# Attention inside a fused attention and FFN kernel: two units in each slot instead of one

## What was changed

Units 2 to 23 are handled in pairs. Scores of both units of a pair stand in one step, their key transposes two steps later as a stage `keys` of their own, their outputs and state sums two steps after that, and the transposes of the outputs another two steps later: four slots every eight steps. The scans and the scaling keep a step each; those of units 2 and 3 move to steps 0 to 5. Scores of a pair take four banks: both `a_ps`, `t_ps`, and the bank of the hidden product `h_ps` that is free in that step; the next first product into that bank waits for the first mask. Keys and queries get four buffers, masked scores, turned keys and outputs two each, the kept last products four. The loads of units 2 and 3 move among those of the weights. The diff is cut: the changes of `att_of`, `turn_bank`, the counts in `update_state` and `outputs`, and the smaller DMA scratch that makes room are left out.

```diff
@@ -35,19 +35,25 @@
 G32_RING, G_RING = 2, 3
 RAW_FIRST, RAW_SECOND = 11, 4
 EARLY = 4
+QK_RING, KEPT_RING = 4, 4
 
 SEG = CHUNK + 1
 SCAN = PAIRS * SEG
 
 
 PLAN = {}
-for _n in range(1, N1):
-    for _j in range(SIZES[_n]):
-        _u, _turn = STARTS[_n] + _j, FT * (_n - 1) + 12 - 4 * (SIZES[_n] - 1 - _j)
-        for _stage, _lag in (("prod", 5), ("inv", 4), ("scale", 3), ("scores", 2), ("mix", 1), ("turn", 0)):
-            PLAN.setdefault(_turn - _lag, []).append((_stage, _u))
-ORDER = ("turn", "scores", "prod", "inv", "scale", "mix")
-FIRST_PLAN = [("scores", 0), ("scores", 1), ("outputs", 0), ("sums", 0), ("outputs", 1), ("turn", 0), ("sums", 1), ("turn", 1)]
+SCORED_AT = {}
+PIECES = ((("prod", 13), ("inv", 12), ("scale", 11)), (("prod", 9), ("inv", 8), ("scale", 7)))
+FIRST_PIECES = ((("prod", 12), ("inv", 11), ("scale", 10)), (("prod", 9), ("inv", 8), ("scale", 7)))
+for _p in range(1, UNITS // 2):
+    _turn = 12 + 8 * (_p - 1)
+    SCORED_AT[_turn - 6] = _p
+    for _i in range(2):
+        for _stage, _lag in (("scores", 6), ("keys", 4), ("mix", 2), ("turn", 0)) + (FIRST_PIECES if _p == 1 else PIECES)[_i]:
+            PLAN.setdefault(_turn - _lag, []).append((_stage, 2 * _p + _i))
+ORDER = ("turn", "scores", "keys", "prod", "inv", "scale", "mix")
+FIRST_PLAN = [("keys", 0), ("scores", 0), ("keys", 1), ("scores", 1), ("outputs", 0), ("sums", 0), ("outputs", 1),
+              ("turn", 0), ("sums", 1), ("turn", 1)]
 WARM = 24
 FILL = {("scores", 0): 5, ("turn", 1): 4}
 
@@ -101,17 +107,17 @@
-        qk_sb = sb("qk_sb", [P, 2, 2, PAIRS, CHUNK])
+        qk_sb = sb("qk_sb", [P, QK_RING, 2, PAIRS, CHUNK])
-        p_last = sb("p_last", [P, 2, PAIRS])
-        k_tok = sb("k_tok", [P, PAIRS, ROWS])
-        att = sb("att", [P, 2, PAIRS, CHUNK])
-        o_tok = sb("o_tok", [P, D_MODEL])
+        p_last = sb("p_last", [P, KEPT_RING, PAIRS])
+        k_tok = sb("k_tok", [P, 2, PAIRS, ROWS])
+        att = sb("att", [P, 2, 2, PAIRS, CHUNK])
+        o_tok = sb("o_tok", [P, 2, D_MODEL])
...
@@ -222,8 +228,27 @@
             return u // 2 + 1
 
 
-        def scores_bank(u, e):
-            return y_ps[e] if u == 1 else a_ps[e]
+        def scores_bank(u, e, s):
+            if u < 2:
+                return (a_ps, y_ps)[u][e]
+            return a_ps[e] if u % 2 == 0 else (t_ps, h_ps[s % 2])[e]
+
+        def outputs_bank(u):
+            return (a_ps, y_ps)[u][0] if u < 2 else a_ps[u % 2]
+
+        def sums_of_pair(u):
+            half = PAIRS * HD
+            bank, at = ((a_ps, y_ps)[u][1], 0) if u < 2 else (t_ps, half * (u % 2))
+            return bank[:, at:at + half].rearrange("p (h d) -> p h d", h=PAIRS)
+
+        def scored(u, e):
+            return 2 * u + e + 1 if u < 2 else 4 * (u // 2) + (2, 0)[u % 2] + e + 1
+
+        def masked_at(u, e):
+            return 2 * u + e + 1 if u < 2 else 4 * (u // 2) + ((3, 4), (2, 1))[u % 2][e]
+
+        def pair_masked(u):
+            return 2 * u + 2 if u < 2 else 4 * (u // 2) + 4
 
 
         def h_bank(s):
...
@@ -255,10 +277,10 @@
                 sp.dma_start(by_pair(alpha_sb[0:ROWS, u % 2, 0:SCAN])[:, :, 1:SEG], decays[u]).then_inc(alpha_loaded[u % 2], 16)
 
             def load_qk(u):
-                if u >= 2:
-
-                    sp.wait_ge(outputs_done, u - 1)
-                sp.dma_start(qk_of(u)[0:ROWS], qk[u]).then_inc(qk_loaded[u % 2], 16)
+                if u >= QK_RING:
+
+                    sp.wait_ge(outputs_done, u - QK_RING + 1)
+                sp.dma_start(qk_of(u)[0:ROWS], qk[u]).then_inc(qk_loaded[u % QK_RING], 16)
 
             def load_v(u):
                 if u >= 2:
@@ -291,15 +313,17 @@
             for i in range(2):
                 load_weights(i)
             sp.dma_start(slopes[:], alpha).then_inc(slopes_loaded, 16)
-            for i in range(2, 8):
+            for i in range(2, 7):
                 load_weights(i)
             load_alpha(2)
             load_qk(2)
-            load_v(2)
-            for i in range(8, RAW_FIRST):
+            for i in range(7, 9):
                 load_weights(i)
             load_alpha(3)
             load_qk(3)
+            for i in range(9, RAW_FIRST):
+                load_weights(i)
+            load_v(2)
             load_v(3)
             for i in range(RAW_FIRST, FT):
                 load_weights(i)
...
@@ -399,15 +423,14 @@
                 if not keeps_state(u):
                     return
                 act.wait_ge(k_turned, states_before(u) + 1)
-                ge(act, state_summed, states_before(u))
-                nc.scalar.activation(k_tok[:], turn_bank(u)[:, 0:PAIRS * P].rearrange("p (h r) -> p h r", h=PAIRS)[:, :, 0:ROWS],
+                ge(act, state_summed, states_before(u - 1) if u >= 2 else 0)
+                nc.scalar.activation(k_tok[:, u % 2], turn_bank(u)[:, 0:PAIRS * P].rearrange("p (h r) -> p h r", h=PAIRS)[:, :, 0:ROWS],
                                      ACT.Copy).then_inc(k_tok_done, 1)
 
             def copy_outputs(u):
                 act.wait_ge(outputs_done, u + 1)
-                if u > 1:
-                    act.wait_ge(o_turned, u)
-                nc.scalar.activation(out_tok(u), scores_bank(u, 0)[:, 0:D_MODEL],
+                ge(act, o_turned, u - 1)
+                nc.scalar.activation(o_tok[:, u % 2], outputs_bank(u)[:, 0:D_MODEL],
                                      ACT.Copy).then_inc(o_tok_done, 1)
 
             def turn_hi(u):
...
@@ -530,24 +553,27 @@
 
             def scale_k_q(u):
                 dve.wait_ge(inv_done, u + 1)
-                dve.wait_ge(qk_loaded[u % 2], 16 * load_count(u))
+                dve.wait_ge(qk_loaded[u % QK_RING], 16 * (u // QK_RING + 1))
                 k = qk_of(u)[0:ROWS, 1]
                 nc.vector.tensor_tensor(k, k, by_pair(inv[0:ROWS])[:, :, 1:SEG], ALU.mult).then_inc(k_scaled, 1)
                 q = qk_of(u)[0:ROWS, 0]
                 nc.vector.tensor_tensor(q, q, by_pair(prod[0:ROWS])[:, :, 1:SEG], ALU.mult).then_inc(q_scaled, 1)
 
-            def mask(u):
-                for e in range(2):
-                    dve.wait_ge(scores_done, 2 * u + e + 1)
-                    if u > 1:
-                        dve.wait_ge(outputs_done, u)
-                    nc.vector.tensor_tensor(att_of(u)[:, e], scores_bank(u, e)[:, :].rearrange("p (h t) -> p h t", h=PAIRS),
-                                            causal[:].to_broadcast([P, PAIRS, CHUNK]), ALU.mult).then_inc(masked, 1)
+            def mask(u, e, s=0):
+                dve.wait_ge(scores_done, scored(u, e))
+
+                ge(dve, outputs_done, u - 1)
+                nc.vector.tensor_tensor(att_of(u)[:, e], scores_bank(u, e, s)[:, :].rearrange("p (h t) -> p h t", h=PAIRS),
+                                        causal[:].to_broadcast([P, PAIRS, CHUNK]), ALU.mult).then_inc(masked, 1)
+
+            def mask_pair(u, s):
+                for x, e in ((u + 1, 1), (u + 1, 0), (u, 0), (u, 1)):
+                    mask(x, e, s)
 
             def update_state(u):
                 if not keeps_state(u):
                     return
-                dve.wait_ge(state_summed, states_before(u) + 1)
+                dve.wait_ge(state_summed, states_before(u) + 1 if u < 2 else states_before(u - u % 2 + 2))
                 dve.wait_ge(outputs_done, u + 1)
                 dve.wait_ge(last_kept, u + 1)
                 if u >= 2:
...
@@ -661,33 +688,43 @@
 
         @block.tensor
         def _(pe):
-            def scores(u):
+            def turn_keys(u):
+                if not keeps_state(u):
+                    return
                 qk_ = qk_of(u)
                 pe.wait_ge(k_scaled, u + 1)
-                if keeps_state(u):
-                    if u >= 2:
-
-                        pe.wait_ge(x_lo_done, u)
-                    for h in range(PAIRS):
-                        last = nc.tensor.transpose(turn_bank(u)[:, h * P:h * P + ROWS], qk_[0:ROWS, 1, h], ident[0:ROWS, 0:ROWS])
-                    last.then_inc(k_turned, 1)
+                if u >= 2:
+
+                    pe.wait_ge(masked, pair_masked(u))
+                for h in range(PAIRS):
+                    last = nc.tensor.transpose(turn_bank(u)[:, h * P:h * P + ROWS], qk_[0:ROWS, 1, h], ident[0:ROWS, 0:ROWS])
+                last.then_inc(k_turned, 1)
+
+            def scores(u, s=0):
+                qk_ = qk_of(u)
                 pe.wait_ge(q_scaled, u + 1)
                 if u >= 2:
 
-                    pe.wait_ge(o_tok_done, u)
-                    ge(pe, state_done, 2 * states_before(u))
+                    pe.wait_ge(x_lo_done, u - u % 2)
+                    ge(pe, state_done, 2 * states_before(u - u % 2))
+                if u >= 2 and u % 2 == 1:
+
+                    pe.wait_ge(g_done, s + 1)
                 for h in range(PAIRS):
                     for e in range(2):
                         r = slice(ODD * e, ODD * e + HD)
```

(96 more changed lines are left out.)

## What the kernel has to compute

```python
def _attn_ref(q, k, v, alpha):
    for t in range(S):
        state = alpha[:, :, t, :, None] * state + np.einsum('bhd,bhe->bhde', k[:, :, t], v[:, :, t])
        y[:, :, t] = np.einsum('bhd,bhde->bhe', q[:, :, t], state)
...
def _moe_ref(x, w_in, w_out, alpha):
    h = x @ w_in
    g = np.maximum(h, 0.0) + alpha * np.minimum(h, 0.0)
    return g @ w_out
...
def _moe2_ref(x, w_in, w_out):
    h = x @ w_in
    g = np.where(h >= 1.0, h, np.where(h <= -1.0, 0.0, (h + 1.0) ** 2 / 4.0))
    return g @ w_out
```

## Baseline

| | |
|---|---|
| time, median of 3 runs | 908.63 us (908.45 to 908.67) |
| profiled execution | 908.45 us, span 906.6 us |
| TensorE matmul busy | 897.6 us (99%) |
| VectorE busy | 445.6 us (49%) |
| ScalarE busy | 300.3 us (33%) |
| GpSimd busy | 301.8 us (33%) |
| chain that ended last | 96% TensorE, 2% VectorE |
| granted TensorE clock | full in every stretch |
| DMA | 39.44 MB, mean 44 GB/s |

### Profiler output for the unedited kernel

How to read it: one execution, slowest core, us unless ns; L and a number is a source line. 1 busy time by engine, 2 the same in 40 slices (tenths; PEclk the granted TensorE clock), 3 DMA queues, 4 the chain that set the end, 5 groups by cost and what they waited for, 6 DMA issues and landing times.

```text
span 906.6 us, 14263 instructions
## 1 busy us (share of the span) xinstructions
PE 897.6 (99%) x5754; PEld 755.4 (83%) x5754; DVE 445.6 (49%) x614; ACT 300.3 (33%) x561; POOL 301.8 (33%) x267
## 2 busy tenths in 40 slices
PE   8999999999999999999999999999999999999998
PEld 7999988888888888888888888888888888888886
DVE  7887665555566555564245633333333333333332
ACT  4543332223223222322345532332232332332222
POOL 4333232222323232232234343243343343252322
PEclk9999999999999999999999999999999999999999
DMA  9522211112111111110123100100100100100101
GB/s 302 164 60 78 73 51 40 40 44 66 40 40 45 46 41 40 40 30 8 62 70 104 36 1 1 35 1 0 35 1 1 35 1 1 36 1 0 35 1 35
DMA packets 31984, 39.44 MB, mean 44 GB/s; under 512 B 2096, under 2 KB 25136, under 8 KB 31920
## 3 DMA queue, kind: packets, MB, share of 16 engines
q1 hardware_dynamic: 31920, 38.55, 13.9%
HBM read 33.82 MB, written 4.72 MB: 43 GB/s over the span
## 4 chain that ended last, share of the span: by engine, by line
PE 96%; DVE 2%; issue 0%; ACT 0%; DVEq 0%
PE y_ps L745 14%; PE y_ps L747 14%; PE y_ps L746 14%; PE h_ps L745 11%; PE h_ps L747 10%; PE h_ps L746 10%; PE a_ps L746 3%; PE a_ps L747 3%; PE a_ps L745 3%; PE a_ps L682 3%; PE a_ps L703 2%; PE a_ps L696 2%; PE t_ps L746 1%; PE t_ps L747 1%; PE t_ps L745 1%; PE t_ps L725 1%
## 5 line engine op out<-in xcount | busy, mean ns | idle before, releaser
L355 POOL TENSOR_TENSOR g_lo<-g,g_hi 128x512 fp32r<-128x512 f32 (+1 forms) x208 | 254.9, 1226 | 586.1 <-ACT g_hi L443 586.1
L745 PE MATMUL y_ps<-g_lo,w_hi 128*128 128x512 f32 (+1 forms) x624 | 233.3, 374 | 0.5 <-POOL g_lo L355 0.5
L747 PE MATMUL y_ps<-g_hi,w_lo 128*128 128x512 f32 (+1 forms) x624 | 232.6, 373 | 0.0
L746 PE MATMUL y_ps<-g_hi,w_hi 128*128 128x512 f32 (+1 forms) x624 | 232.5, 373 | 0.0
L436 ACT ACTIVATE g<-h_ps 128x512 f32<-128x512 f32 (+1 forms) x151 | 83.4, 552 | 328.3 <-PE h_ps L747 323.5
L588 DVE SCALAR_TENSOR_TENSOR g<-g 128x512 f32<-128x512 f32 x96 | 66.4, 692 | 227.6 <-ACT g L436 227.6
L745 PE MATMUL h_ps<-x_lo,w_hi 128*128 128x512 f32 (+1 forms) x453 | 173.2, 382 | 1.6 <-ACT w_hi L396 1.6
L747 PE MATMUL h_ps<-x_hi,w_lo 128*128 128x512 f32 (+1 forms) x453 | 166.4, 367 | 0.0
L746 PE MATMUL h_ps<-x_hi,w_hi 128*128 128x512 f32 (+1 forms) x453 | 166.4, 367 | 0.0
L745 PEld LDWEIGHTS y_ps<-g_lo,w_hi 128*128 128x128 f32 x624 | 117.4, 188 | 22.0 <-issue 0.9
L746 PEld LDWEIGHTS y_ps<-g_hi,w_hi 128*128 128x128 f32 x624 | 117.4, 188 | 20.7
(11 more groups left out here) (85 smaller groups left out, 807.9 us busy)
## 6 DMA issues: line engine op xcount, KB each, us to landing
qk_sb<-qk SPq DMA_DIRECT2D x24, 448.0 KB, 4.1
y_all<-w SPq DMA_DIRECT2D x16, 384.0 KB, 8.3
alpha_sb<-decays SPq DMA_DIRECT2D x24, 224.0 KB, 3.1
v_sb<-v SPq DMA_DIRECT2D x24, 192.0 KB, 4.2
y<-y_all SPq DMA_DIRECT2D x18, 256.0 KB, 2.6
qk_sb<-w SPq DMA_DIRECT2D x8, 384.0 KB, 3.0
alpha_sb<-w SPq DMA_DIRECT2D x4, 384.0 KB, 3.4
att<-w SPq DMA_DIRECT2D x4, 384.0 KB, 3.3
```

What stands on the lines that cost most here:

```text
L355: nc.gpsimd.tensor_tensor(g_lo[:, s % G_RING, 0:w_], g32[:, s % G32_RING, 0:w_], g_hi[:, s % G_RING, 0:w_].bitcast(F32), ALU.subtract).the ...
L745: nc.tensor.matmul(out_, wh, lo, start=start, stop=False)
L746: nc.tensor.matmul(out_, wh, hi, start=False, stop=False)
L747: last = nc.tensor.matmul(out_, wl, hi, start=False, stop=stop)
```

## Timing with the edit

New time over old: 0.9984, so close to no change.

| | before | after |
|---|---|---|
| time, median (runs) | 908.56 us (11) | 907.01 us (11) |
| lowest to highest | 908.22 to 909.13 | 905.95 to 908.57 |
| ratio after / before, 95% interval | | 0.9984 [0.9977, 0.9992] |
| profiled execution | 908.45 us, span 906.6 us | 906.43 us, span 904.7 us |
| TensorE idle for VectorE's scaled queries | 1.1 us in 2 waits | 5.1 us in 3 waits |

The kernel is 1.55 us or 0.16% faster, less than half of the 3.8 us that I forecast. The time lies inside my range of 901.8 to 908.4 us, and the outcome is the one to which I gave 0.17 (within 0.2%), not the one to which I gave 0.72 (faster). The runs also spread over 2.6 us, where those of the kernel before stay within 0.9 us.

What follows compares the result with a forecast made beforehand. TensorE, busy for 99% of the span, was taken to bound the kernel. From 908.6 us, 5.7 us of gain and 1.9 us of loss (1.5 us first block, 0.4 us masks) gave 904.8 us, range 901.8 to 908.4 us.

Steps and rivals of the forecast that it cites:

- The prediction's price for the first block: First block: pieces of units 2 and 3 moved into steps 0 to 5 delay scores; 1.5 us lost, net of replaced waits.
- The other bursts have two steps, over 8 us, to end in: VectorE and ScalarE: bursts other than the first block's and the first mask have over 8 us; no loss charged.
- TensorE's stream bounds the kernel, and fewer entries of attention into it make it shorter: TensorE, busy 99% of the span: same arithmetic, fewer changes between FFN and attention; six slots per pair of units become four.
- The gain of 5.7 us: TensorE, 11 pairs: fewer slots save 0.35 to 0.65 us each, 3.9 to 7.1 us in all, 5.7 us taken.
- The 0.35 us for fewer returns and entries: TensorE, per pair: two returns to the FFN, 0.11 us each, and the mix slot's second entry go, perhaps 0.35 us.
- the term of key transposes and scores: TensorE, per pair: both changes from key transposes to the scores' shape, about 0.16 us each, go; up to 0.3 us.
- The mask handshake: After the scores: first product waits for one mask, ending about when the second unit's 1.1 us of scores does; 0.4 us in all.

## Afterwards

### Why the prediction was wrong

The forecast was 904.8 us, measured were 907.0 us (908.6 us before). The sum was 5.7 us of gain from fewer slots against 1.5 us of loss in the first block and 0.4 us for the masks. In the profiles (906.6 and 904.7 us) the change gained about 8.7 us and lost about 6.7 us. That the time still lies inside the range of 901.8 to 908.4 us is luck: gain and loss were both forecast too small.

**The main cause: TensorE stood 2.67 us for VectorE in the first block (the first 16 FFN steps, 256 columns wide), and its clock fell behind that stall.** The prediction's price for the first block, 1.5 us net of the waits that it replaces, is the step that failed: it counted TensorE's wait and had no term for the clock. The waits up to the first pair's turn grew by 2.1 us. On top of that the granted clock went from full to half, 2.4 to 1.2 GHz (0.87, 0.50 and 0.78 of full in three stretches of 2 us), which is 1.7 us in the profiled execution and 3.4 us in the profile of a variant with a longer dip. Ten idle matmuls in the stall kept the clock full and took the time from 906.3 to 903.4 us, both with the loads of later units issued by pair. Taking the stall away instead, with the first pair's TensorE work one step later, took it from 906.3 to 902.7 us. So 3.7 us hang on the stall, and about 3.0 us of them are the clock. The filled stall and the removed one differ by only 0.7 us; without the stall, new waits of 0.82 us for a mask and 0.23 us for an activation stand in its place.

**Why the stall was longer than priced.** The pieces of the first pair were put into six steps in a row, in which VectorE needs about 2.9 us and TensorE 2.2 us. I had both numbers and did not multiply: six times 0.7 us is over 4 us of backlog, less what slack there is. TensorE stood 2.67 us for the scaling of unit 3, and another 0.74 us for a low part whose activation stood behind a scan; with the activation ahead of the scans that wait of 0.74 us went.

**What is known of the clock.** The Trainium skill, in "TensorE: Matmul & The Clock Gate", Part 1, says that the throttled state is the default and that activity lifts it; the runs agree in that useless activity in the stall kept the clock full. The length of the dip differs from execution to execution (mean clocks of 0.994 to 0.998). It does not explain the spread of the times by itself: the kernel after spread over 2.6 us, but with the loads by pair, and the dip still there, over 1.0 us.

**"The other bursts have two steps, over 8 us, to end in": wrong for VectorE in the narrow blocks, and for one transfer.** In the 256-column blocks two steps are some 4.4 us and not 8. Pair 2 waited 1.27 us and pair 4 1.16 us, 2.4 us that the sum did not have. Pair 4's wait began with decays queued behind values that waited for the pair before; it went with the loads issued by pair. Pair 2's began with VectorE idle for 1.8 us until both sums of the pair were there, followed by 3.4 us of state updates; with a scan moved into that gap it went, and the time fell from 902.7 to 901.0 us.

**TensorE's stream bounds the kernel, and fewer entries of attention into it make it shorter: right.** Eight 512-column FFN steps with two units went from 41.46 to 40.68 us. With the transposes of the two units put back into slots of their own they took 0.15 us more, with the outputs put back 0.35 us more.

**The gain of 5.7 us (0.35 to 0.65 us for a pair, 0.52 us taken) was too small.** It is 0.78 us in the wide blocks, 6.2 us for eight pairs, and about 2.5 us for the first three together, by difference. The 0.35 us for fewer returns and entries is about right, 0.38 us by the trace, but split otherwise than priced: the transposes of the outputs save 0.05 us and not 0.11 us, the outputs 0.33 us. Coming back is indeed some 0.1 us slow, behind six transposes (nine products in 2.14 us instead of 2.04) as behind three (2.16 us), but six in one slot take 0.57 us and not twice 0.24 us, so little of it is saved. A slot of outputs costs more because it also begins late: the last FFN product and the first of the outputs are 0.32 us apart, two FFN products 0.23 us. In front of the scores it is 0.31 us, while a slot of transposes begins after 0.23 us. The Trainium skill, in "TensorEngine Tiling (Array Packing)", Key Properties, says that changing the tiling mode drains TensorE; the late start in front of work on part of the array, and none in front of transposes, agrees with it. What was mis-sized is the term of key transposes and scores, at most 0.3 us and taken at about half of that: the traces give 0.37 us. No run tests this part by itself.

**The mask handshake, 0.4 us in all: not needed in this kernel.** It shows as no wait in the kernel after, and as 0.82 us in the first pair once that pair is no longer held up by the scaling.

Put together for the profiled executions: 8.7 us gained; lost were 2.1 us of waits in the first block, 1.7 us of clock, 2.4 us of waits of pairs 2 and 4, and 0.5 us by which the FFN began later (22.89 against 22.41 us). That makes 2.0 us, by spans it is 1.9 us. The gain of the first pair, 1.3 us, is what is left over at its turn and holds whatever else differs there. The later start stays open; in other variants with the same start it came at 22.3 to 22.9 us. With the schedule mended and the pairs kept (first pair a step later, loads by pair, odd unit's pieces a step earlier, activation ahead of the pieces in six steps) the kernel took 900.2 us.

### What to carry to other kernels

When work is grouped to spare the bounding engine's switches, count its helpers' work step by step where the steps are shortest, and add up the backlog over consecutive steps instead of comparing one step. Look at what each queued transfer waits for, not only at when its own buffer is free: issue first what needs nothing from the newest results. And give a stall of TensorE a second term for its clock: here 2.67 us of standing were followed by a dip that cost about 3 us more, and work without use in the stall, or a later place for the slot, avoided it.

### What the runs showed of the hardware

- A stall of 2.67 us was followed by a fall of the granted clock to half, for about 3.4 us in one profile and 6.8 us in another (twice the loss of 1.7 and 3.4 us). Waits of up to 1.5 us were not followed by one in the profiles here. But three of eleven executions of the kernel with such a wait, none of them profiled, had a mean clock of 0.998 and took 2 us longer; where their clock fell is not known. Ten idle float32 matmuls of 128 columns (2.50 us) kept the clock full and were worth about 3.0 us.
- A slot of float32 transposes between 512-column products costs TensorE 0.08 us beyond the transposes, a slot of outputs (tiles of 64 columns) 0.35 us beyond the outputs.
- The 128x768 subtraction took VectorE 0.93 to 1.7 us in the first block and GpSimd 2.3 to 2.8 us, and moving two of eleven to the emptier engine made the kernel 0.5 to 1.0 us slower: TensorE then waited 1.35 and 1.07 us for low parts behind them.
